# Expert ranks and totals of a full token tile: three matmuls over a three-slot stretch instead of five

### What does this kernel compute?

```python
def reference(x, moe params, moe2 params):
    X = np.fft.fft(np.fft.fft(x, axis=1), axis=2).real      # x: 8 x 3072 x 256
    x = X.reshape(24576, 256)
    for layer in (1, 2):
        # layer 1: both sides normalised, divided by tau; layer 2: x @ w_gate
        logits = gate(x)                                     # 24576 x 8 experts
        e = argmax(logits, axis=1)
        g = softmax(logits)[arange, e]
        # the one chosen expert of each token, w1[e]: 256 x 1024, w2[e]: 1024 x 256
        x = g[:, None] * (maximum(x @ w1[e], 0) @ w2[e])
    return x
```

### What was edited?

The one-hot buffer gets a third slot of 8 columns, set to zero once. The triangular matrix is multiplied with all three slots in one matmul of 24 columns, which writes the ranks of both halves within themselves, and zeros where the totals go. One matmul with the matrix of ones, over the first half's one-hot read twice, adds the first half's totals to the second half's ranks and to the totals. A third adds the second half's totals to the totals. Tiles of one half keep their two matmuls; layer 2 has no `ranks`.

```diff
-                    onehot2 = sb(name + "onehot", [P, 2, E], bf16, sm)
+                    onehot2 = sb(name + "onehot", [P, 3, E], bf16, sm)
...
+                    if m == 0:
+                        nc.vector.memset(onehot2[:, 2, :], 0.0)
                     low_x(0, 0, False)
...
-                        nc.tensor.matmul(rank2[:, 0, :], tri_bf[:], onehot2[:, 0, :], start=True, stop=True)
-                        nc.tensor.matmul(rank2[:, 1, :], tri_bf[:], onehot2[:, 1, :], start=True, stop=False)
-                        nc.tensor.matmul(rank2[:, 1, :], ones_bf[:], onehot2[:, 0, :], start=False, stop=True)
-                        nc.tensor.matmul(total2, ones_bf[:], onehot2[:, 0, :], start=True, stop=False)
+                        nc.tensor.matmul(rbank[:, 0:3 * E], tri_bf[:], onehot2[:, :, :].rearrange("p s e -> p (s e)"), start=True, stop=False)
+                        nc.tensor.matmul(view(rbank[:], E, [(E, 2), (1, E)]), ones_bf[:],
+                                         view(onehot2[:, :, :], 0, [(0, 2), (1, E)]), start=False, stop=False)
                         nc.tensor.matmul(total2, ones_bf[:], onehot2[:, 1, :], start=False, stop=True).then_inc(rank_ready, 1)
```

### Where does the old version spend its time?

The page is one execution under the profiler, slowest core; times in us unless marked ns, Lnnn a source line. Parts: engine busy times, 40 slices in busy tenths (PEclk is TensorE's granted clock), DMA queues, the critical chain, the costliest instruction groups (busy, mean ns, idle before and its releaser), DMA issues. The chain is left out here.

```text
span 2873.2 us, 63085 instructions
## 1 busy us (share of the span) xinstructions
PE 2677.4 (93%) x22938; PEld 2423.1 (84%) x22938; DVE 1293.3 (45%) x3964; ACT 1168.1 (41%) x2527; POOL 630.2 (22%) x639
## 2 busy tenths in 40 slices
PE   5878874799999999999999969999999999999998
PEld 5767764699999999999999958999999999999997
DVE  8888782344444444444444433232333333323232
ACT  2655652344444434434444423333333333333332
POOL 2456455011111111111111111111111111111111
PEclk9989896899999999999999989999999999999999
DMA  9578755336355545353635242253341523264220
GB/s 290 163 203 229 218 174 154 96 119 234 92 192 169 166 158 176 121 176 116 224 93 189 61 129 68 87 181 133 117 152 51 199 72 115 65 212 141 89 91 29
DMA packets 250197, 412.56 MB, mean 144 GB/s; under 512 B 41354, under 2 KB 192671, under 8 KB 236704
## 3 DMA queue, kind: packets, MB, share of 16 engines
q1 hardware_dynamic: 221568, 332.60, 36.9%
q0 software_dynamic: 28320, 75.94, 7.7%
HBM read 776.27 MB, written 133.29 MB: 317 GB/s over the span
## 5 line engine op out<-in xcount | busy, mean ns | idle before, releaser
L1186 DVE SCALAR_TENSOR_TENSOR m_hT_low<-m_hbank,m_hT_high 128x512 bf16<-128x512 f32 (+1 forms) x824 | 554.0, 673 | 1386.7 <-ACT m_hT_high L1299 1386.6
L1368 PE MATMUL m_hbank<-m_xT_low,up_high 128*128 128x256 bf16 (+1 forms) x3296 | 755.4, 272 | 0.0
L1370 PE MATMUL m_hbank<-m_xT_top,up_low 128*128 128x256 bf16 (+1 forms) x3296 | 745.7, 269 | 0.0
L1388 PE MATMUL m_ybank<-down_high,m_hT_low 128*128 128x264 bf16 (+1 forms) x3184 | 732.7, 278 | 0.0
L1390 PE MATMUL m_ybank<-down_low,m_hT_high 128*128 128x264 bf16 (+1 forms) x3184 | 728.8, 272 | 0.0
L1299 ACT ACTIVATE m_hT_high<-m_hbank 128x512 fp32r<-128x512 f32 (+1 forms) x824 | 480.2, 583 | 576.1 <-PE m_hbank L1370 575.8
L1365 PE MATMUL m_hbank<-m_xT_high,up_high 128*128 128x256 f32 (+1 forms) x3296 | 588.8, 301 | 6.0 <-DVE m_xT_low L1174 6.0
L1331 ACT ACTIVATE m_yr<-m_ybank,m_meta 128x264 f32<-128x264 f32 (+1 forms) x398 | 169.0, 474 | 777.8 <-PE m_ybank L1390 777.6
L1365 PEld LDWEIGHTS m_hbank<-m_xT_high,up_high 128*128 128x128 f32 x3296 | 443.2, 190 | 17.6 <-DVE m_xT_low L1174 7.2
L1385 PE MATMUL m_ybank<-down_high,m_hT_high 128*128 128x264 f32 (+1 forms) x3184 | 432.5, 288 | 1.0 <-issue 1.0
L1159 POOL DMA_INDIRECT records<-m_yr,m_idx x199 | 193.5, 972 | 1003.6 <-DVE m_idx L1244 906.2
(11 more groups left out here) (196 smaller groups left out, 2159.6 us busy)
## 6 DMA issues: line engine op xcount, KB each, us to landing
up_high<-w_high SPq DMA_DIRECT2D x210, 1024.0 KB, 6.5
down_high<-w_high SPq DMA_DIRECT2D x103, 1056.0 KB
up_low<-w_low SPq DMA_DIRECT2D x210, 512.0 KB, 8.0
down_high<-w_high SPq DMA_DIRECT2D x104, 1024.0 KB, 5.4
down_low<-w_low SPq DMA_DIRECT2D x103, 528.0 KB
down_low<-w_low SPq DMA_DIRECT2D x104, 512.0 KB, 6.9
m_xt<-records SPq DMA_DIRECT2D x192, 258.0 KB, 3.0
m_raw<-in_weights SPq DMA_DIRECT2D x66, 249.0 KB, 3.1
```

What stands on the lines that cost most here:

```text
L1186: nc.vector.scalar_tensor_tensor(hT_low[:, j % 2, 2 * i:2 * i + 2, 0:w], hbank[i][:].rearrange("p (c t) -> p c t", c=2)[:, :, 0:w], 0.0, h ...
L1368: nc.tensor.matmul(h, top_half(up_high[:, j % 2, at:at + P]), xT_low[:, c, 0:w], start=False, stop=False, skip_group_check=True)
L1370: done = nc.tensor.matmul(h, up_low[:, j % 2, at:at + P], xT_top[:, c, 0:w], start=False, stop=(c == 1), skip_group_check=True)
L1388: nc.tensor.matmul(y, hT_low[:, j % 2, c, rows], top_half(down_high[:, j % 2, cols]), start=False, stop=False, skip_group_check=True)
```

### What were the times without the change?

| what | value |
|---|---|
| median of 3 runs | 2875.61 us (2873.82 to 2877.97) |
| profiled execution, own time | 2875.27 us |
| its span | 2873.2 us |
| TensorE matmul busy | 2677.4 us, 93% of the span |
| TensorE weight load busy (overlaps) | 2423.1 us, 84% |
| VectorE busy | 1293.3 us, 45% |
| ScalarE busy | 1168.1 us, 41% |
| GpSimd busy | 630.2 us, 22% |

### What did the forecast say?

TensorE was taken to bound layer 1. Two matmuls fewer at 26 ns in 96 full tiles save 5.0 us, with wider columns and the memset free: 2875.6 less 5.0 is 2870.6; predicted 2870.7 us, range 2867.5 to 2874.8.

### What happened to the run time?

Run time stayed within half a per cent, down by 0.18%.

The changed kernel takes 2869.27 us (median of 20 runs, 2866.23 to 2872.07), the kernel before 2874.40 us (20 runs beside them, 2872.77 to 2877.97). The ratio is 0.9982, 95% interval 0.9975 to 0.9989: 5.1 us less, inside the 0.2% around no change and close to its edge. The interval alone leaves room for 3.2 to 7.2 us. The profiled execution has a span of 2866.1 us and 62702 instructions, 383 fewer than before: two matmuls and two weight loads fewer in each of 96 tiles are 384, and the memset is one more.

What follows compares the result with a forecast made beforehand.

Steps and rivals of the forecast that it cites:

- 52 ns a tile: Ranks step of layer 1's 96 full tiles: two of five matmuls go, 26 ns each, 5.0 us in all.
- That TensorE's time goes straight to the end: Layer 1: TensorE, busy 1152.87 of 1160 us, sets the pace; whatever it no longer issues comes straight off the end.
- VectorE waited for the ranks: Layer 1: VectorE waited 0.7 us in all, so when it handles the ranks does not matter.
- The price from the distance of starts, not from the duration: Ranks step: five overlapping matmuls take 0.13 us, so each costs 26 ns, not its 166 to 169 ns duration.
- That width is free: Ranks matmuls: 24 columns stream in 10 ns, below the 26 ns slot; charged in full, 1 us would be given back.
- The way to a slower kernel: Ranks step: double read or accumulation stalls TensorE some 0.1 us beyond the 52 ns saved, about 2883 us; slower: chance 0.07.

### Why was the prediction right?

**What set the time.** The main cause of the gain is two fixed slots of TensorE's time, 25 ns each from start to start, that each of 96 full tiles no longer uses: 49.9 ns a tile, 4.8 us in the kernel, of 5.1 us measured (2874.40 to 2869.27 us, ratio 0.9982, interval 0.9975 to 0.9989, which is 3.2 to 7.2 us). The prediction said 52 ns a tile, 5.0 us, and 2870.7 us. That is 1.4 us above the measured time, 1.2 us of it because it started from 2875.6 us, the median of three runs. With the five matmuls put back and all else of the change kept, the ratio to the kernel before was 1.0002, and the stretch from the first to the last ranks step of a full tile was again 1145.7 us, against 1140.5 in the changed kernel; the gain hangs on the matmuls alone.

**That TensorE's time goes straight to the end.** The prediction took this from TensorE being busy for 1152.87 of 1160 us of layer 1 at the full granted clock. It held in both directions. Three ranks matmuls a tile, four and five made that stretch 1140.5, 1143.0 and 1145.7 us long, and ten small ones on top of the three made it 1164.7: every slot appears in the time, none is hidden behind other work. It held also because nothing else moved: VectorE waited for the ranks 0.7 us before and 0.6 us after, and TensorE was idle for 2.1 us of the stretch in both.

**The price from the distance of starts, not from the duration.** A ranks matmul is printed with a duration of 166 to 169 ns. Two of those in 96 tiles would have been 32 us, six times what was measured. The prediction divided the 0.13 us from the first of the five to the next work by five and got 26 ns; in the trace's finer starts the distances are 28, 25, 25, 25 and 25. The 28 stays with the first one, so what goes is 2 x 25, and the term was 2 ns a tile too large.

**That width is free.** The prediction compared 24 columns at 0.43 ns, 10 ns, with the 26 ns that an 8-column matmul occupies, and charged nothing. Ten extra matmuls per tile of 8 columns and ten of 24 gave the same stretch, 1164.7 us, where a charge by the column would have added 6.6 us. The start distances stayed at 25 ns. What holds the slot at 25 ns, the matmul or its weight load, no run separates. The Trainium skill states the same floor: in "TensorE: Matmul & The Clock Gate", section "Wait — 56ns, not 53.3ns?", start-to-start never drops below about 25 ns however small N is. This trace agrees, with 25 ns at 8, 16 and 24 columns, each matmul with its own weight load.

**The way to a slower kernel.** It was that the repeated read, or the accumulation on a region just written, stalls TensorE by some 0.1 us more than the 52 ns saved, for 2883 us. By its own figures that sum is 2 us short: 96 x 0.1 us on top of 2875.6 are 2885 us. No such stall came: ten extra matmuls of exactly that form in each tile made the stretch 1164.7 us too, to the tenth the time of ten plain ones, where 0.1 us each would have added 96 us. And merging only the triangular matmuls took 2.7 us off the stretch, so the double read had the other 2.5 us, a full share.

**What the sum left out.** Layer 1 gained 0.43 us in places that the change does not touch, 4.6 ns a tile, mostly at f32 matmuls by the second expert weights (`down`), which come next. That term was missing, and its cause is open. It is larger than the 2 ns a tile by which the slots were over-priced, and the two partly cancel: by luck the total came within 0.1 us of the 5.0 us forecast, far closer than the interval of 4 us can tell.

### What carries over to other kernels?

Where TensorE has almost no idle time (2.1 of 1145.7 us here), price a small matmul by the distance from its start to the next start, in the timeline, and multiply by the count; its printed duration was over six times too large here. A matmul of 8 columns and one of 24 cost the same slot, so pad or repeat operands to make fewer and wider ones: one extra slot of zeros and one repeated slot were free, and each matmul less was worth 25 ns. When the effect is a fifth of a per cent, compare the stretch in which the change acts (5.2 us here) and not the whole spans (7.1 us apart), which carry the variation of the other stages.

### What did the runs show of the hardware that was not expected?

A bf16 matmul of 128 columns with its own weight load, ten in a row, took 57.7 ns from start to start ((655.9 - 78.6) / 10), at the full granted clock (2.4 GHz), where proportion from 256-column matmuls, 0.11 us apart, gave 55 ns. Here 655.9 and 78.6 ns are the mean times from the first ranks matmul of a tile to the work that follows the last, with and without the ten. The Trainium skill, "TensorE: Matmul & The Clock Gate", section "Back-to-back issue gap", gives about 81 ns a matmul for a stream of weight loads and matmuls at N=128, and N/2.4 + 2.5, or 55.8 ns, for the isolated gap. The measurement, 57.7 ns with a weight load before each matmul, is close to the second and far below the first, and it is what holds for this kernel.

The stretches repeat better than the kernels' times. In one profile of each, the three kernels with ten extra small matmuls a tile, and the two with five, agreed to 0.1 us over 1164.7 and 1145.7 us, while the medians of whole runs of the one kernel before, on different chips, were 2871.35, 2872.64 and 2874.40 us.
